# A gated linear-attention, conv-MLP and MLP kernel: keys turned by VectorE and laid out through device memory, residual rows through device memory, a new order in the first stretch

## The chip, the cores and the metric

One Trainium2 chip, one of its cores. The metric is device time in microseconds (us) of one execution. PE is TensorE (PEld its weight loads), DVE VectorE, ACT ScalarE, POOL GpSimd, SP SyncE, which here only issues transfers (its queue is SPq).

## What is computed

```python
# q, k, v, alpha: (4 batches, 8 heads, 768 tokens, 48); alpha in 0.8 .. 1.0
for t in range(S):
    state = alpha[:, :, t, :, None] * state + np.einsum('bhd,bhe->bhde', k[:, :, t], v[:, :, t])
    y[:, :, t] = np.einsum('bhd,bhde->bhe', q[:, :, t], state)
x = y, heads side by side                                   # (4, 768, 384)
h = maximum(x @ w_in, 0)                                    # 384 -> 1024
x = (h * sigmoid(conv3_over_tokens(h))) @ w_out             # -> 384
xn = (x - mean) / sqrt(var + 1e-6) * g_ln
out = x + maximum(xn @ w_ch1, 0) @ w_ch2                    # 384 -> 1536 -> 384
```

All inputs are float32. Each weight and each activation of the MLPs is split into two fp32r parts, so that one product is three matmuls.

## The kernel before

**Tiling.** Attention goes by 24 chunks of 128 tokens (6 in each batch, n = 0 to 23). The MLPs go by 8 windows of 384 tokens (g = 0 to 7). Chunks 0 to 3 and most of the weight splitting lie ahead of the first window, in `lead_in`. Window g works, beside its MLP, on the three chunks A = 4 + 3g, Bc = 5 + 3g and Cc = 6 + 3g, and prepares An = 7 + 3g, the A of the window after it. The last chunk of each batch (n = 5, 11, 17, 23) leads to no state update. After chunk 23 there is none, so window 7 holds MLP work alone.

**A chunk's stages.** "a": the decays are laid channel by token and turned into running products (a scan for each of four pairs of heads, L679), and `ends` keeps the last column (L686). "inv": four reciprocals (L699). "qk": queries and keys are brought channel by token and scaled (for n of 6 and over L711 to L721, whose last instruction releases `hats_done`; the keys lie in the decays' own buffer meanwhile). "sc": PE makes the scores (L839), ACT copies them (L565), POOL masks them (L524). "kt": the scaled keys are needed token by channel for the update, so PE turns them by four transposes (L855) into PSUM and ACT copies them to `k_row` (L569). "out": PE makes the outputs (L870, L880). "upd": PE multiplies `k_row` with the values (L900). "state" and "x": DVE adds to the state (L647, L651), ACT and DVE split the outputs (L573, L729). For n under 6 the inputs come in token by channel and PE turns decays, keys and queries as well (L807, L822, L823). For n of 6 and over they are loaded by four DMAs each (`by_fours`, L414) in pieces from which DVE's 32x32 transposes make the channel-by-token layout.

**A window's stages.** For each of 8 tiles of 128 hidden channels: "hid" (PE, nine matmuls, L920 to L926; ACT copies to `h`, L583, and starts the convolution, L589), "gate" (DVE's two taps L738, ACT's sigmoid L593, DVE's L745, L749, L751), three tiles behind it "proj" (PE, L945 to L950). Then "cx" (the projected rows split, L597, L755), and for each of 12 tiles "z" (PE, L965 to L971; ACT L605, DVE L773) and, three behind it, "proj2" (L994 to L999; the last one L987 to L989). "turn" is DVE's transpose of the residual into `turned` (L761), `move_rows` (L455) lays it out as rows by 16 DMAs within SBUF, "stat" takes the rows' variance (L765 to L770), and "res" scales and adds (L779), after which ACT issues the stores. In the first window "mean" (PE, L1012) and "centre" (DVE, L632) also prepare the six parts of w_ch1, and "piece" splits weights (ACT L550, L554; POOL L512, L517).

**What sets the order.** Each engine runs the same written plan in program order and only waits on semaphores. `beside`, in `window`, says after which MLP stage each attention stage stands; the first window has a table of its own. A z tile f can start when z tile f - 2 has gone through DVE, a proj2 tile f when tile f has, and hid tile f when tile f - 2 has been copied by ACT. SP issues all loads and `move_rows` in one written order, and a wait in it holds back all that stands behind: in window g, `load_decays(Cc)`, `load_values(Bc)`, `move_rows(g)`, `load_keys(Cc)`, then `load_decays(An)`, `load_values(Cc)`, `load_keys(An)`.

```python
("z", 6): [("a", Cc)],
("z", 9): [("qk", Cc)],          # the first window's own table
("proj2", 6): [("a", An)],
("proj2", 7): [("sc", Cc), ("kt", Cc)] + inverses(An),
```

Of the kernel before, what the change touches and what calls it, by code (L numbers as in the profile page):

```python
# [5 lines left out]
ALU = mybir.AluOpType  # L6
# [4 lines left out]
P = 128  # L11
# [4 lines left out]
def gated_attention_conv_mlp_kernel(nc, q, k, v, alpha, w_in, conv_w, w_out, g_ln, w_ch1, w_ch2, out):  # L16
# [53 lines left out]
    def lead_in():  # L70
# [7 lines left out]
        plan = [("keep", 4), ("a", 0)] + inverses(0, 0, 1, 2, 3) + [("qk", 0), ("small", 0), ("a", 1), ("keep", 8)]  # L78
# [19 lines left out]
    def with_pieces(plan):  # L98
# [5 lines left out]
                  ("hid", 7): [("centre", CH1[5])],  # L104
# [14 lines left out]
    def window(g):  # L119
# [22 lines left out]
        def inverses(n):  # L142
            return [("inv", (n, i)) for i in range(NI)]

        beside = {("gate", LAG - 1): [("kt", A)],
                  ("proj", FT1 - LAG): [("a", Bc)],
# [6 lines left out]
                  ("proj2", 2): [("sc", Bc), ("kt", Bc)] + inverses(Cc),  # L153
                  ("proj2", 3): [("out", Bc), ("upd", Bc), ("state", Bc), ("x", Bc)],
                  ("z", 6): [("qk", Cc)],
                  ("proj2", 5): [("a", An)],
                  ("proj2", 6): [("sc", Cc), ("kt", Cc)] + inverses(An),
                  ("proj2", 7): [("out", Cc), ("upd", Cc), ("state", Cc), ("x", Cc)],
                  ("z", 11): [("qk", An)]}
        if g == 0:  # L160
            beside = {("cx", CT - 1): [("qk_turn", A)] + inverses(A)[:2],
                      ("z", 0): inverses(A)[2:3],
                      ("z", 1): inverses(A)[3:] + [("qk_scale", A)],
                      ("z", 3): [("sc", A), ("kt", A)],
                      ("proj2", 1): [("a", Bc)],
                      ("z", 4): [("out", A), ("upd", A), ("state", A), ("x", A)] + inverses(Bc),
                      ("proj2", 3): [("qk", Bc)],
                      ("z", 6): [("a", Cc)],
                      ("proj2", 4): [("sc", Bc), ("kt", Bc)] + inverses(Cc),
                      ("proj2", 5): [("out", Bc), ("upd", Bc), ("state", Bc), ("x", Bc)],  # L170
                      ("z", 9): [("qk", Cc)],
                      ("proj2", 6): [("a", An)],
                      ("proj2", 7): [("sc", Cc), ("kt", Cc)] + inverses(An),
                      ("proj2", 8): [("out", Cc), ("upd", Cc), ("state", Cc), ("x", Cc)],
                      ("z", 11): [("qk", An)]}
# [12 lines left out]
    with ExitStack() as ctx:  # L188
# [17 lines left out]
        ident = sb("ident", [P, P])  # L206

# [98 lines left out]
        k_loaded = [sem(f"k_loaded{i}") for i in range(2)]  # L306
        a_late = sem("a_late")
# [21 lines left out]
        krow_copied = sem("krow_copied")  # L329
        u_done = sem("u_done")  # L330
# [17 lines left out]
        blocks_turned = sem("blocks_turned")  # L348
        rows_moved = sem("rows_moved")
# [21 lines left out]
        def updates_before(n):  # L371
            return (n // NCH) * NUP + n % NCH

# [24 lines left out]
        def _(sp):  # L398


            def by_tokens(into, t, n, loaded):

                u = n % NCH
                to = into[:, 0:HB].rearrange("s (h e) -> s h e", h=H)[:, :, 0:D]
                sp.dma_start(to, t[n // NCH:n // NCH + 1, :, u * P:(u + 1) * P, :].rearrange("b h s d -> s (b h) d")).then_inc(loaded, 16)

# [40 lines left out]
            def move_rows(g):  # L447

                sp.wait_ge(blocks_turned, (g + 1) * CT)
                sp.wait_ge(stored, 16 * rows(g, 0))  # L450
                for i in range(NQ):
                    for j in range(NQ):
                        held = turned[j * Q:(j + 1) * Q, :, :, i * Q:(i + 1) * Q]
                        to = xrows[i * Q:(i + 1) * Q, :, :].rearrange("p j (c q) -> p j c q", c=CT)[:, :, :, j * Q:(j + 1) * Q]
                        sp.dma_start(to, held).then_inc(rows_moved, 16)  # L455

            load_decays(0)
# [16 lines left out]
            for n in range(AHEAD + 2, NCHUNK):  # L474
# [584 lines left out]
```

## Time and profile before

| | us |
|---|---|
| runs shown (3): median | 649.28 |
| runs shown: lowest to highest | 647.94 to 649.66 |
| the profiled execution's own time | 649.31 |
| its span in the trace | 647.5 |
| PE busy in it | 627.6 |
| DVE busy in it | 519.2 |
| ACT busy, POOL busy | 228.3, 82.8 |
| mean granted TensorE clock, as a share of full speed | 0.992 |

The span is the first to the last recorded instruction. The execution's own time is 1.8 us longer, for what lies around it. Times in the rows are from the span's start. "Busy" of PE has modelled ends, so a busy PE can still stand still for a moment.

### The profile page before, as it was taken

To read this page: it belongs to the slowest core of one execution; us is meant where nothing else is said; L and a number is where in the kernel's file an instruction comes from. 1 tells how busy PE (TensorE), PEld (TensorE's weight loads), DVE (VectorE), ACT (ScalarE), POOL (GpSimd) and SP (SyncE) were. 2 spreads that over 40 slices of the span, in tenths; PEclk is the share of its full clock that TensorE was granted. 3 is DMA by queue.
4 is the path that set the end of the run, shared out by engine and by line. 5 is a ranking of instruction groups with operands and counts; after the bars stand their busy time and mean duration, and the time that the engine had idled before them with its cause. 6 is when DMAs were issued, how large, how long until landed. Compare 5 with 4: busy or idle time off the path is not lost.

```text
span 647.5 us, 12752 instructions
## 1 busy us (share of the span) xinstructions
PE 627.6 (97%) x5077; PEld 600.7 (93%) x5077; DVE 519.2 (80%) x965; ACT 228.3 (35%) x452; POOL 82.8 (13%) x111
## 2 busy tenths in 40 slices
PE   7999998799999999999999999999999999999998
PEld 6789897699999999999999999999999999999897
DVE  6989867789988899779988899779997899239513
ACT  2563533144321642234322443225422343215310
POOL 2840444100001000010001000010000100010001
PEclk9999999699999999999999999999999999999999
DMA  9970124320262112630153202630135201110021
GB/s 233 313 200 2 24 59 103 86 86 8 52 153 64 58 37 38 162 97 1 44 111 93 86 20 44 157 112 2 38 62 147 85 2 24 28 37 1 6 32 37
DMA packets 123237, 47.65 MB, mean 74 GB/s; under 512 B 86799, under 2 KB 122410, under 8 KB 123178
## 3 DMA queue, kind: packets, MB, share of 16 engines
q1 hardware_dynamic: 113696, 34.23, 23.6%
q10 hardware_dynamic: 9482, 12.60, 5.6%
q8 instruction: 40, 0.66, 0.4%
q14 instruction: 19, 0.16, 0.1%
HBM read 37.37 MB, written 4.72 MB: 65 GB/s over the span
## 4 chain that ended last, share of the span: by engine, by line
PE 75%; DVE 16%; issue 3%; SPq 2%; ACT 2%; ACTq 1%; DMA 1%; POOL 0%; DVEq 0%; POOLq 0%
PE bank L965 8%; PE bank L966 7%; PE bank L971 7%; PE bank L994 7%; PE bank L999 7%; PE bank L995 7%; DVE cv L738 4%; PE bank L945 4%; PE bank L950 4%; PE bank L946 3%; PE bank L839 3%; PE bank L870 3%; PE bank L920 2%; PE bank L926 2%; PE bank L921 2%
## 5 line engine op out<-in xcount | busy, mean ns | idle before, releaser
L605 ACT ACTIVATE g_hi<-bank 128x384 fp32r<-128x384 f32 x96 | 47.6, 496 | 176.0 <-PE bank L971 176.0
L965 PE MATMUL bank<-x_hi,w_ch_hi 128*128 128x384 f32 x288 | 100.9, 350 | 1.1 <-ACT x_hi L597 0.6
L966 PE MATMUL bank<-x_hi,w_ch_lo 128*128 128x384 f32 x288 | 97.0, 337 | 0.0
L738 DVE SCALAR_TENSOR_TENSOR cv<-h,small_t,cv 128x384 f32<-128x384 f32 x128 | 78.2, 615 | 19.9 <-ACT cv L589 12.8
L773 DVE SCALAR_TENSOR_TENSOR g_lo<-bank,g_hi 128x384 fp32r<-128x384 f32 x96 | 52.0, 543 | 49.3 <-ACT g_hi L605 48.7
L994 PE MATMUL bank<-w_ch_hi,g_hi 128*128 128x384 f32 x264 | 88.6, 335 | 0.0
L995 PE MATMUL bank<-w_ch_lo,g_hi 128*128 128x384 f32 x264 | 88.3, 334 | 0.0
L524 POOL TENSOR_SCALAR_AFFINE_SELECT sc<-sc 128x512 f32<-128x512 f32 x48 | 31.2, 673 | 377.4 <-ACT sc L565 377.4
L699 DVE RECIPROCAL k_main<-decay 128x128 f32<-128x128 f32 x88 | 75.3, 908 | 4.4 <-PE bank L855 4.4
L945 PE MATMUL bank<-g_hi,w_out_hi 128*128 128x384 f32 x192 | 66.9, 348 | 2.3 <-DVE g_hi L749 1.8
L971 PE MATMUL bank<-x_lo,w_ch_hi 128*128 128x384 f32 x288 | 66.0, 337 | 0.0
L920 PE MATMUL bank<-xt_hi,w_in_hi 128*128 128x386 f32 x192 | 65.3, 340 | 0.1
L921 PE MATMUL bank<-xt_hi,w_in_lo 128*128 128x386 f32 x192 | 65.1, 339 | 0.0
L946 PE MATMUL bank<-g_hi,w_out_lo 128*128 128x384 f32 x192 | 64.5, 336 | 0.0
L583 ACT ACTIVATE h<-bank 128x385 f32<-128x385 f32 x64 | 31.1, 486 | 82.3 <-PE bank L926 41.8
L999 PE MATMUL bank<-w_ch_hi,g_lo 128*128 128x384 f32 x264 | 60.0, 335 | 0.0
L965 PEld LDWEIGHTS bank<-x_hi,w_ch_hi 128*128 128x128 f32 x288 | 54.5, 189 | 4.0 <-ACT x_hi L597 0.9
L966 PEld LDWEIGHTS bank<-x_hi,w_ch_lo 128*128 128x128 f32 x288 | 54.6, 190 | 0.0
L971 PEld LDWEIGHTS bank<-x_lo,w_ch_hi 128*128 128x128 f32 x288 | 51.8, 189 | 0.2
L994 PEld LDWEIGHTS bank<-w_ch_hi,g_hi 128*128 128x128 f32 x264 | 49.7, 188 | 0.1
L995 PEld LDWEIGHTS bank<-w_ch_lo,g_hi 128*128 128x128 f32 x264 | 49.7, 188 | 0.0
L999 PEld LDWEIGHTS bank<-w_ch_hi,g_lo 128*128 128x128 f32 x264 | 47.0, 188 | 0.0
(116 smaller groups left out, 1128.3 us busy)
## 6 DMA issues: line engine op xcount, KB each, us to landing
a_in<-in_alpha_dram SPq DMA_DIRECT2D x72, 96.0 KB, 2.4
q_in<-in_q_dram SPq DMA_DIRECT2D x72, 96.0 KB, 2.4
k_in<-in_k_dram SPq DMA_DIRECT2D x72, 96.0 KB, 2.4
loaded<-in_moe_w_ch_dram ACTq DMA_DIRECT2D x12, 384.0 KB, 6.3
scratch<-scratch SPq DMA_DIRECT2D x128, 36.0 KB, 2.0
out_dram<-scratch ACTq DMA_DIRECT2D x24, 192.0 KB, 2.5
v_in<-in_v_dram SPq DMA_DIRECT2D x22, 192.0 KB, 2.8
loaded<-in_moe_w_in_dram ACTq DMA_DIRECT2D x6, 256.0 KB, 5.5
```

Source lines behind the costliest of these rows:

```text
L699: nc.vector.reciprocal(k_hat(u)[:, cols], decay[u % 2][:, cols]).then_inc(inv_done, 1)
L738: nc.vector.scalar_tensor_tensor(out=cv[:, n % LAG, :], in0=h[:, tiles1(g, n) % NH, w + tap:w + tap + W], scalar=taps[:, tap, n:n + 1], in ...
L920: pe.matmul(dst, hi[:, wcols], xt_hi[:, c, o:o + WH], start=c == 0, stop=False)
L921: pe.matmul(dst, lo[:, wcols], xt_hi[:, c, o:o + WH], start=False, stop=False)
L945: pe.matmul(ps_acc[c][:, 0:W], hi[:, wcols], g_hi[:, f % LAG, :], start=f == 0, stop=False)
L946: pe.matmul(ps_acc[c][:, 0:W], lo[:, wcols], g_hi[:, f % LAG, :], start=False, stop=False)
L965: pe.matmul(dst, hi[:, wcols], x2_hi[:, c, :], start=c == 0, stop=False)
L966: pe.matmul(dst, lo[:, wcols], x2_hi[:, c, :], start=False, stop=False)
L971: ins = pe.matmul(dst, hi[:, wcols], x2_lo[:, c, :], start=False, stop=c == CT - 1)
L994: pe.matmul(ps_acc[j][:, 0:C], part, hi[:, wcols], start=f == 0, stop=False)
L995: pe.matmul(ps_acc[j][:, 0:C], part, lo[:, wcols], start=False, stop=False)
L999: ins = pe.matmul(ps_acc[j][:, 0:C], part, hi[:, wcols], start=False, stop=False)
```

## The change

Six edits. (1) Ahead of chunk 0 the decays come by two DMAs of four heads each, and a new stage "a_first" turns and scans the first half. Two of the four filler matmuls stand before it and two after. (2) For chunks of 6 and over "kt" is gone from PE and ACT: DVE turns the scaled keys by 32x32 blocks right behind `hats_done`, SP writes them to a scratch in device memory by one DMA and reads them back into `k_row` by four DMAs of 128-byte pieces. (3) The residual rows go the same way: one DMA out, four back, in place of 16 within SBUF. (4) The first window's table of attention stages is laid anew, and in the other windows "out", "upd", "state" and "x" of Bc and Cc stand one proj2 later. (5) `ends` is made by two instructions, each with one tensor input. (6) The centring of the last part of w_ch1 stands behind gate 7 in place of hid 7.

```diff
-        plan = [("keep", 4), ("a", 0)] + inverses(0, 0, 1, 2, 3) + [("qk", 0), ...
+        plan = [("keep", 2), ("a_first", 0)] + inverses(0, 0, 1) + [("keep", 2), ("a", 0)] + inverses(0, 2, 3) + [("qk", 0), ...
...
-                  ("hid", 7): [("centre", CH1[5])],
+                  ("gate", 7): [("centre", CH1[5])],
...
-        beside = {("gate", LAG - 1): [("kt", A)],
-                  ("proj", FT1 - LAG): [("a", Bc)],
+        beside = {("proj", FT1 - LAG): [("a", Bc)],
...
-                  ("proj2", 2): [("sc", Bc), ("kt", Bc)] + inverses(Cc),
-                  ("proj2", 3): [("out", Bc), ("upd", Bc), ("state", Bc), ("x", Bc)],
+                  ("proj2", 2): [("sc", Bc)] + inverses(Cc),
+                  ("proj2", 4): [("out", Bc), ("upd", Bc), ("state", Bc), ("x", Bc)],
...
-                  ("proj2", 6): [("sc", Cc), ("kt", Cc)] + inverses(An),
-                  ("proj2", 7): [("out", Cc), ("upd", Cc), ("state", Cc), ("x", Cc)],
+                  ("proj2", 6): [("sc", Cc)] + inverses(An),
+                  ("proj2", 8): [("out", Cc), ("upd", Cc), ("state", Cc), ("x", Cc)],
...
+            beside = {("cx", CT - 1): [("qk_turn", A)] + inverses(A)[:1],
+                      ("z", 0): inverses(A)[1:2],
+                      ("z", 1): inverses(A)[2:] + [("qk_scale", A), ("a", Bc)],
+                      ("z", 3): [("sc", A), ("kt", A)] + inverses(Bc)[:2],
+                      ("proj2", 1): [("out", A), ("upd", A), ("state", A), ("x", A)],
+                      ("z", 4): inverses(Bc)[2:],
+                      ("proj2", 2): [("qk", Bc)],
+                      ("z", 5): [("a", Cc)],
+                      ("proj2", 3): [("sc", Bc), ("kt", Bc)],
+                      ("z", 6): inverses(Cc),
+                      ("proj2", 4): [("out", Bc), ("upd", Bc), ("state", Bc), ("x", Bc)],
+                      ("z", 7): [("qk", Cc)],
+                      ("z", 8): [("a", An)],
+                      ("proj2", 6): [("sc", Cc), ("kt", Cc)],
+                      ("z", 9): inverses(An),
+                      ("proj2", 9): [("out", Cc), ("upd", Cc), ("state", Cc), ("x", Cc)],
                       ("z", 11): [("qk", An)]}
...
+            def send_keys(n):
+                if n >= EARLY and has_update(n):
+                    m = updates_before(n) - KT_EARLY
+                    sp.wait_ge(keys_turned, m + 1)
+                    sp.wait_ge(krow_moved, 16 * NQ * m)
+                    sp.dma_start(key_blocks[:, :], decay[n % 2][:, :]).then_inc(keys_out, 16)
+            def fetch_keys(n):
+                if n >= EARLY and has_update(n):
+                    m = updates_before(n) - KT_EARLY
+                    sp.wait_ge(u_done, updates_before(n))
+                    sp.wait_ge(keys_out, 16 * (m + 1))
+                    for i in range(NQ):
+                        held = key_blocks.rearrange("(j t) (p i c) -> i t p j c", j=NQ, i=NQ, c=Q)[i]
+                        to = k_row[i * Q:(i + 1) * Q, :].rearrange("t (p j c) -> t p j c", p=NP, j=NQ)
+                        sp.dma_start(to, held).then_inc(krow_moved, 16)
...
                 load_values(n)
+                if beside_rows:
+                    send_rows(g)
+                send_keys(n)
                 if n + 1 < NCHUNK:
                     load_keys(n + 1)
+                fetch_keys(n)
+                if beside_rows:
+                    fetch_rows(g)
...
-                        nc.vector.tensor_tensor(ends[:, n % 3, :, :], last, own[:, :]...broadcast_to([P, NP, 2]), ALU.mult)
+                        for i in range(2):
+                            ins = nc.vector.tensor_scalar(ends[:, n % 3, :, i:i + 1], last, own[:, i:i + 1], None, ALU.mult)
...
+                            if has_update(n):
+                                dve.wait_ge(hats_done, n + 1)
+                                nc.vector.transpose(keys[:, :], k_hat(n)[:, :]).then_inc(keys_turned, 1)
...
                     ps_g = banks(n)[2]
-                    pe.wait_ge(krow_copied, updates_before(n) + 1)
+                    pe.wait_ge(krow_copied, copies_before(n + 1))
+                    pe.wait_ge(krow_moved, moves_before(n + 1))
```

## Rows read from the trace of the kernel before

**Rows 1.** The page: PE's busy time, DVE's slices, the granted clock's slices.
```profile
PE 627.6 (97%) x5077; PEld 600.7 (93%) x5077; DVE 519.2 (80%) x965; ACT 228.3 (35%) x452; POOL 82.8 (13%) x111
...
DVE  6989867789988899779988899779997899239513
...
PEclk9999999699999999999999999999999999999999
```

**Rows 2.** PE's waits, whole span: total us, times, longest us.
```profile
PE bank L839 <- DVE k_main L721: 7.2, 1, 7.2
```

**Rows 3.** SP's queue, 80 to 122 us: start us, us, what it issues.
```profile
89.52 11.43 SPq L455 DMA_DIRECT2D scratch<-scratch  x16
...
105.01 1.81 SPq L414 DMA_DIRECT2D a_in<-in_alpha_dram  x4
```

**Rows 4.** DVE's timeline, first window, with the idle time before.
```profile
110.10 1.10 DVE L674 STREAM_TRANSPOSE decay<-a_in 128x512 f32<-128x512 f32 x1 [3.23 <-DMA a_in<-in_alpha_dram]
...
116.84 0.75 DVE L721 SCALAR_TENSOR_TENSOR k_main<-decay,own_keys,k_main 128x512 f32<-128x512 f32 x1
```

**Rows 5.** Busy time by stretch: PE, PEld, DVE, ACT, POOL, then granted clock, DMA.
```profile
117.65:123.45 5.80, 5.80 (x30) 5.58 (x31) 2.58 (x4) 1.65 (x3) 1.22 (x2) 0.50 0.55 151
```

**Rows 6.** DVE's key transposes as a group; PE's four transposes in the chain.
```profile
L719 DVE STREAM_TRANSPOSE decay<-k_in 128x512 f32<-128x512 f32 x18 | 19.7, 1092 | 2.6 <-DMA k_in<-in_k_dram 1.0
...
177.02 0.59 PE bank L855 x4
```

**Rows 7.** Timelines where window 1 meets window 2: DVE, ACT, DVE, PE.
```profile
209.27 1.66 DVE L779 SCALAR_TENSOR_TENSOR scratch<-bank,rstd,scratch 128x384 f32<-128x384 f32 x3
...
211.41 0.49 ACT L583 ACTIVATE h<-bank 128x385 f32<-128x385 f32 x1 [6.35 <-DVE scratch L779]
...
215.68 0.36 DVE L749 CAST g_hi<-cv 128x384 fp32r<-128x384 f32 x1
...
216.09 0.44 PE L945 MATMUL bank<-g_hi,w_out_hi 128*128 128x384 f32 x1
```

**Rows 8.** Window 1, chunk 8's keys and update: DVE, ACT, SP, the chain.
```profile
174.51 0.75 DVE L721 SCALAR_TENSOR_TENSOR k_main<-decay,own_keys,k_main 128x512 f32<-128x512 f32 x1
...
191.04 0.49 ACT L605 ACTIVATE g_hi<-bank 128x384 fp32r<-128x384 f32 x1 [2.63 <-PE bank L971]
...
184.60 1.85 SPq L414 DMA_DIRECT2D k_in<-in_k_dram  x4
...
182.40 0.60 PE bank L900 x16
```

**Rows 9.** DMA issues by tile: count, KB each, median us to landing.
```profile
scratch<-scratch SPq DMA_DIRECT2D x128, 36.0 KB, 2.0
out_dram<-scratch ACTq DMA_DIRECT2D x24, 192.0 KB, 2.5
v_in<-in_v_dram SPq DMA_DIRECT2D x22, 192.0 KB, 2.8
```

**Rows 10.** The chain's first pieces; landing of the first decay load, issued at 0.8.
```profile
2.75 2.08 PE bank L1019 x8
4.82 0.87 PE bank L807 x4
5.79 0.74 DVE decay L679 x2
...
DMA to landing us min/median/max: 2.8/2.8/2.8
```

**Rows 11.** `ends`: all 24 (ns least, median, most); timelines of DVE and POOL.
```profile
L686 DVE TENSOR_TENSOR ends<-decay,own x24: 166/167/1732, 7.2 to 537.5; 128x8 f32<-128x8 f32 x24
...
37.60 1.73 DVE L686 TENSOR_TENSOR ends<-decay,own 128x8 f32<-128x8 f32 x1
...
37.48 1.82 POOL L517 TENSOR_TENSOR w_out_lo<-loaded,w_out_hi 128x768 fp32r<-128x768 f32 x1 [0.49 <-ACT w_out_hi L554]
```

**Rows 12.** PE's timeline at the last proj of the first window.
```profile
70.08 0.44 PE L945 MATMUL bank<-g_hi,w_out_hi 128*128 128x384 f32 x1 [0.94 <-DVE g_hi L749]
```

More of the change, by code:

```diff
@@ L664, in run @@
                         nc.vector.tensor_scalar(shares[:, :], gain, 1.0 / C, None, ALU.mult).then_inc(shares_done, 1)
+                    elif what == "a_first":
+                        dve.wait_ge(a_half, 1)
+                        for p in range(NP // 2):
+                            cols = slice(p * P, (p + 1) * P)
+                            ins = nc.vector.tensor_tensor_scan(out=decay[0][:, cols], data0=banks(1)[0][:, cols], data1=ident[:, :],
+                                                               initial=1.0, op0=ALU.mult, op1=ALU.bypass)
+                        ins.then_inc(decay_half, 1)
                     elif what == "a":
@@ L676, in run @@
                             steps = decay[n % 2]
-                        for p in range(NP):
+                        for p in range(NP // 2 if n == 0 else 0, NP):
                             cols = slice(p * P, (p + 1) * P)
@@ L795, in _, with a_first_half @@
         def _(pe):
+            def a_first_half(g, n):
+                pe.wait_ge(a_first, 16)
+                for p in range(NP // 2):
+                    ins = pe.transpose(banks(1)[0][:, p * P:(p + 1) * P], a_early[0][:, p * P:(p + 1) * P], ident[:, :])
+                ins.then_inc(a_half, 1)
             def a(g, n):
@@ L803, in a @@
                     pe.wait_ge(decay_done, before + 1)
-                    pe.wait_ge(krow_copied, updates_before(before + 1))
+                    if n == AHEAD + 2:
+                        pe.wait_ge(centred, CT * (F2 // CW))
+                    else:
+                        pe.wait_ge(krow_copied, updates_before(before + 1))
                 ps_e = banks(n)[0]
-                for p in range(NP):
+                for p in range(NP // 2 if n == 0 else 0, NP):
                     ins = pe.transpose(ps_e[:, p * P:(p + 1) * P], a_early[a_slot(n)][:, p * P:(p + 1) * P], ident[:, :])
@@ L1025, in run @@
             def run(g, plan):
-                stages = {"small": turn_small, "a": a, "qk": qk, "qk_turn": qk, "sc": scores, "kt": turn_keys, "out": outputs, "upd": update, "hid": hid, "proj": proj,
+                stages = {"small": turn_small, "a_first": a_first_half, "a": a, "qk": qk, "qk_turn": qk, "sc": scores, "kt": turn_keys, "out": outputs, "upd": update, "hid": hid, "proj": proj,
                           "z": z, "proj2": proj2, "mean": mean, "keep": keep_busy}
```

91 lines of the change are left out of this document (54 added, 37 removed).

## The prediction

> **What bounds the kernel now.** First the page: PE is busy 627.6 of 647.5 us, DVE 519.2, in most slices eight or nine tenths [rows 1]. So time is won where PE stands still or runs slowly, or by taking work off PE, and lost where DVE's next result comes late. One slice shows a lower clock. PE's waits explain it: one of 7.2 us, on the scaled keys (L721), is nearly half of all that PE waits [rows 2]. Read back from there: DVE ends L721 at 117.6, having stood 3.2 us before L674 for decays that landed at 110.1 [rows 4]. SP issued those (`load_decays(7)`) at 105.0 to 106.8, because `move_rows(0)` had held its queue from 89.5 to 100.9 with 16 DMAs, 0.7 us each, and chunk 6's eight loads came after it [rows 3]. "a" of chunk 7 stands ahead of "qk" of chunk 6 in the first window's table, and so chunk 6 waits for chunk 7's decays. PE then works from 117.65 to 123.45 at half the clock, 1.2 GHz [rows 5]. Elsewhere PE works through, but where two windows meet DVE sets the pace: "res" starts at 209.27, as soon as "qk" of An is done, ACT's first copy of the next window at 211.41, `g_hi` is ready at 216.04, and PE's proj 0 starts at 216.09 [rows 7].
>
> A measurement of this kernel can tell about 0.3% (2 us) from no change. The sum is made against the profiled execution's own 649.31 us (span 647.5 and 1.8 around it), practically the median of 649.28.
>
> **The parts.**
>
> *First window, new table.* "qk" of chunk 6 now stands two z tiles earlier and ahead of "a" of chunk 7. SP's queue has 5 DMAs for the rows in place of 16, and only the first of them ahead of chunk 6's loads. So the stop of 7.2 us should go, and the 5.8 us at half the clock hold work that takes 2.9 at the full one [rows 2, 5]: 10.1 us. What is late next: I walked the new table with the old durations. PE reaches "sc" of chunk 6 just as its keys are scaled (0 to 1 us of waiting, 0.2 taken). "kt" of chunk 6 goes from PE, 0.6 us [rows 6]. The keys' transpose of chunk 7 is new ahead of "res", 1.1 us (below). Together -10.1 - 0.6 + 0.2 + 1.1 = **-9.4**; bounds -4 (a new wait of half the old one and part of the slow stretch) and -11.
>
> *Keys turned by DVE: the 9 chunks of the z stretches.* 15 chunks of 6 and over have an update. For Bc and Cc (6, 8, 9, 12, 14, 15, 18, 20, 21) "kt" lay between PE's other work, 0.59 us each [rows 6]. Chunk 6 is counted above; eight remain: **-4.7**. ACT's copy costs nothing, it has idle time on both sides. DVE pays 1.1 us more for each (the shape and form of L719, [rows 6]). It lies behind `hats_done`, so "sc" is not held, but all later DVE work of the window is. In window 1 DVE's tiles then reach PE 0 to 0.3 us late, no more, because a z tile looks only at the tile two before it.
>
> *The 6 A chunks (7, 10, 13, 16, 19, 22).* Their "qk" is the last thing DVE does before "res". "res" and all that hangs on it (ACT's copy, two taps, sigmoid, `g_hi`) come 1.1 us later, and nothing in this chain has slack: PE starts proj 0 0.05 us after `g_hi` is ready [rows 7]. The four transposes that go from PE here stood right ahead of proj 0, that is, in this very wait. So each of these borders costs 1.1 us and gives nothing back. One border is in the first window's sum; five remain: **+5.5**. Below: 0, if "res" found its rows late anyway; above +1.3 each.
>
> *The way through device memory, windows 1, 3 and 5 (chunks 8, 14, 20).* Scaled keys are ready at 175.2 [rows 8], turned at 176.3. Then SP: one DMA out (0.7 us to issue), eight loads of chunk 9 that now stand ahead of the fetch (two times 1.9 us, [rows 8]), four fetches (0.7 each, as the 16 of [rows 3], which also have three inner dimensions), and the landing of the last. SBUF to SBUF with 128-byte pieces lands in 2.0, values out of device memory in 2.8 [rows 9]; 2.4 taken. That is 176.3 + 0.7 + 3.8 + 2.8 + 2.4 = 186.0. The write has landed long before (stores take 2.5). PE's "upd" of chunk 8, at 182.4 before, moves one z and one proj2 back (3.12, the sum of ACT's work and idle of one tile) and a "kt" forward: 182.4 + 3.1 - 0.6 = 184.9 [rows 8]. So 1.1 us are lost, of them about 0.2 as late tiles ahead of it and 0.9 as a wait, three times: **+3.3**. Bounds: 0 (issue at 0.45 as these loads have, landing in 2.0) to 2.5 each. Behind PE's wait stands the next z; behind SP's wait for the turned keys stand chunk 9's loads, which still come earlier than before, since 16 row DMAs no longer precede them. For Cc, and for An, several tiles lie between, and I count no wait.
> The Trainium skill, DMA: Bandwidth & Descriptors, section "Why small descriptors are slow (HBM only)", has short pieces costly out of device memory and not within SBUF. By it the new fetches would be slower than the row moves; taken at 1 us more for each of the three chunks, my estimate, the sum would end 3 us higher. The row on the values speaks for a smaller price: pieces of 192 bytes land in 2.8 us against 2.0.
>
> *Residual rows.* 5 DMAs for 16, the reads issued behind chunk Cc's loads. "stat" comes eight tiles after "turn", so the rows have over 20 us: **0**, as long as SP's queue isn't blocked for that long.
>
> *First stretch.* DVE is the bound there from its first scan at 5.79. PE starts the transposes at 4.82, behind four filler matmuls (8 records, 2.08 us), though the whole load had landed at 3.6 [rows 10]. With two of them ahead, half the transposes start at 3.8 and end at 4.2: the scan 1.45 us earlier, less 0.1 for two more waits: **-1.35**. Bounds: 0 (if inputs of a later chunk arrive too late to use it, since one more DMA stands ahead of them) and -1.6. If the first half landed no sooner than the whole, this would still hold, as 3.6 is before 3.8.
>
> *`ends`.* Mostly 0.17 us, once 1.73, beside a subtraction of POOL that ended at the same time, 39.3 [rows 11]. Two instructions for one cost about 0.1 us more in each of 24 chunks, hidden by slack in most. Net **-0.3**, between +1 and -0.9.
> By the Trainium skill, GPSIMD Engine Reference, "Specifications", the SBUF interfaces are shared with VectorE, with contention for instructions with two SBUF inputs or in a two-port mode. The 1.73 agrees with it; the new form has one tensor input, and by that rule is freed from such waits only if it does not run in that mode.
>
> *Centring behind gate 7.* PE's wait of 0.94 before the last proj of the first window [rows 12] comes from `g_hi` held back by the centring; the sigmoid ahead of it stays. **-0.5**, between 0 and -0.9.
>
> Sum: -9.4 - 4.7 + 5.5 + 3.3 - 1.35 - 0.3 - 0.5 = -7.45, so 641.9 us.
>
> **Rivals.**
> - *Fetches late by more than a stop can bear (slower).* Place: "upd" of the nine Bc and Cc chunks, for which SP must first issue eight loads. Price: where PE stands for 4 us or more, the clock may fall too, as in [rows 2, 5], with 2.9 us on top. For: the way is two transfers in series behind a crowded queue. Against: landings of 2.0 to 2.8 [rows 9]. It outweighs the gain from 7.45 / 9 = 0.8 us more for each of nine; at 3 us of waiting for the three Bc (0.9 is in the sum) and 1.5 us for the six Cc it gives 641.9 + 6.3 + 9 = 657.2. Chance 0.06.
> - *DVE becomes the bound of the z stretches.* DVE is at eight to nine tenths [rows 1], and 16.4 us (15 times 1.09) are added. If the nine transposes of Bc and Cc reach PE in full as well, the sum loses 9 x 1.1: 651.8. If half of them do, 646.9. Against: a tile has two stages of slack. Chance 0.1 for 645 to 652.
> - *The first window's wait moves.* "qk" of chunk 6 or its update waits on SP's new order; half of the 10.1 comes back: 647.0. The Trainium skill's rule on short pieces (above) would lead here and to the first rival. Chance 0.12.
> - *The borders cost nothing and the fetches are in time.* 641.9 - 5.5 - 3.3 = 633.1; more likely part of it, 633 to 637.5. Against: the chain of [rows 7]. Chance 0.12.
> - *The forecast itself*, 637.5 to 645.5: chance 0.6.
>
> **Numbers.** Time 641.9. The range takes in the forecast's own, most of the two middle rivals and part of the better one: 635.5 to 647.5. Slower by over 0.3% (above 651.2): 0.06 of the first rival and 0.02 of the second, 0.08. Within 0.3% (647.3 to 651.2): 0.07, from the second and third. Faster: 0.85.
>
> **What would show it.** Right: no wait of PE over 3 us, no slice with a clock under nine tenths after the start; the first scan near 4.3; 17 to 18 us of added DVE transposes, on `decay<-k_main`; at each border of windows a transpose between L721 and "res", and waits of PE of about 1 us in hid 2 or proj 0; waits of L900 on the fetch, three of about 0.9. Wrong: a wait of L900 in many windows, or waits of L965 on L773 (DVE as bound); a clock below full in the z stretches; borders without waits, which would make the kernel faster than I say.

## The result and the profile after

The changed kernel takes 646.23 us (median of 5 runs, 645.2 to 647.25) against 649.28: ratio 0.9954, interval 0.9937 to 0.9971. The gain is 3.05 us where 7.4 were forecast: the time lies within the stated 635.5 to 647.5, but the gain is less than half of the forecast one. The profiled execution takes 646.32 us, its span 644.6; by spans the gain is 2.9.

The page of the changed kernel: busy time, DVE's slices, granted clock's slices.

```profile
PE 621.4 (96%) x5017; PEld 591.9 (92%) x5017; DVE 539.3 (84%) x1004; ACT 221.3 (34%) x437; POOL 82.8 (13%) x111
...
DVE  7999899989987999889998899979999899249513
...
PEclk9999999989999999999999999999999999999999
```

PE has 6.2 us less to do, DVE 20.1 more: 10.7 of them are the 15 transposes of scaled keys (the prediction had 16.4), and 7.9 are `ends`, busy for 15.8 us against 7.9. The slice at six tenths of [rows 1], 113 to 129 us, is full now. The slice behind it, 129 to 145 us, was full and stands at eight. PE's waits (us in total, times, longest):

```profile
PE bank L1035 <- DVE g_hi L829: 4.7, 8, 0.7
PE bank L1010 <- ACT h L642: 4.2, 6, 2.5
PE bank L1109 <- POOL ident L554: 2.8, 1, 2.8
PE bank L913 <- DMA scratch<-in_q_dram: 1.5, 1, 1.5
PE bank L930 <- DVE k_main L797: 1.1, 1, 1.1
PE bank L898 <- DMA h<-in_alpha_dram: 1.0, 1, 1.0
PE bank L990 <- DMA k_row<-key_blocks: 1.0, 1, 1.0
```

The wait of 7.2 us on the scaled keys [rows 2] is one of 1.1. New are 4.2 us on `h`, at the borders of windows, of which one wait has 2.5; and two on inputs of the first stretch. Dated by PE's first matmul of proj 0, z 0 and the next hid 0 of each window, the time went like this (before, after, us):

```
                               before   after   difference   forecast
start to proj 0 of window 0     47.68   48.40     +0.72       -1.65
proj 0 to z 0, window 0         24.92   24.39     -0.53       -0.5
z 0 to hid 0, window 0          60.65   50.89     -9.76       -10.5
first border, hid 0 to proj 0    7.08   10.50     +3.42       +1.1
all from there to the end                         +3.17       +4.1
```

The second, third and last row come within 1 us of the forecast. The first and the fourth fail, by 2.4 and 2.3 us. Here is the first border, DVE's timeline of the changed kernel (start, us, idle before in brackets):

```profile
107.33 0.75 DVE L797 SCALAR_TENSOR_TENSOR k_main<-decay,own_keys,k_main 128x512 f32<-128x512 f32 x1
108.11 0.71 DVE L802 STREAM_TRANSPOSE decay<-k_main 128x512 f32<-128x512 f32 x1
...
112.28 2.01 DVE L755 TENSOR_SCALAR ends<-decay,own 128x4 f32<-128x4 f32 x2
...
125.28 0.71 DVE L802 STREAM_TRANSPOSE decay<-k_main 128x512 f32<-128x512 f32 x1
125.91 0.52 DVE L713 TENSOR_TENSOR state<-bank,ends 128x384 f32<-128x384 f32 x1
126.36 0.54 DVE L809 TENSOR_TENSOR xt_lo<-bank,xt_hi 128x384 fp32r<-128x384 f32 x1
126.82 1.65 DVE L859 SCALAR_TENSOR_TENSOR scratch<-bank,rstd,scratch 128x384 f32<-128x384 f32 x3
```

The scaled keys of chunk 6 are ready at 108.1, in place of 117.6. From 103 us DVE does not pause until 128.5. Chunk 7's keys, their turn, chunk 6's "state" and "x" all stand ahead of "res", which starts at 126.82, 3.1 us after PE began hid 0 (123.68); before the change the two came 0.2 us apart. Beside DVE at 112.28 ran a subtraction of POOL, and the pair for `ends` ended 0.02 us behind it:

```profile
112.43 1.84 POOL L576 TENSOR_TENSOR w_ch_lo<-loaded,w_ch_hi 128x768 fp32r<-128x768 f32 x1 [1.09 <-ACT w_ch_hi L613]
```

In the kernel before, DVE had pauses in this stretch:

```profile
120.87 3.39 DVE L699 RECIPROCAL k_main<-decay 128x128 f32<-128x128 f32 x4 [3.28 <-PE bank L855]
...
127.31 0.56 DVE L654 TENSOR_TENSOR state<-bank,ends 128x384 f32<-128x384 f32 x1
...
129.29 0.56 DVE L773 SCALAR_TENSOR_TENSOR g_lo<-bank,g_hi 128x384 fp32r<-128x384 f32 x1 [0.96 <-ACT g_hi L605]
...
133.47 1.66 DVE L779 SCALAR_TENSOR_TENSOR scratch<-bank,rstd,scratch 128x384 f32<-128x384 f32 x3
```

The first of them is DVE waiting for PE's transposes of chunk 6, which PE made behind its stop and at half the clock. Now that stop is gone, and "a" of chunk 7, which stood ahead of the keys of chunk 6, stands behind them (109.19 to 114.29) and fills the pauses. PE of the changed kernel at hid 2, and the stretch behind it (columns as in [rows 5]):

```profile
129.56 0.69 PE L1010 MATMUL bank<-xt_hi,w_in_hi 128*128 128x386 f32 x1 [2.50 <-ACT h L642]
```

```profile
129.50:132.60 3.10, 3.04 (x10) 3.04 (x11) 2.20 (x4) 2.14 (x5) 0.00 (x0) 0.51 0.93 285
```

A stop of 2.50 us and then 3.1 us at about half the clock (1.2 GHz), which hold work that takes 1.6 at the full one: another 1.5. At a later border, the counterpart of [rows 7]: DVE, DVE, PE.

```profile
203.93 0.71 DVE L802 STREAM_TRANSPOSE decay<-k_main 128x512 f32<-128x512 f32 x1
204.56 1.62 DVE L859 SCALAR_TENSOR_TENSOR scratch<-bank,rstd,scratch 128x384 f32<-128x384 f32 x3
...
211.43 0.45 PE L1035 MATMUL bank<-g_hi,w_out_hi 128*128 128x384 f32 x1 [0.69 <-DVE g_hi L829]
```

From hid 0 to proj 0 it is 7.84 us here against 7.05 before. The mechanism is the forecast one, and the price is smaller: this transpose takes 0.71 us and not the 1.09 of L719. It differs from L719 in that both its sides are contiguous; no run tests whether that is the reason.

The first stretch. DVE's `ends` of the changed kernel, and POOL beside the last of them, as in [rows 11]:

```profile
26.79 0.71 DVE L755 TENSOR_SCALAR ends<-decay,own 128x4 f32<-128x4 f32 x2
...
37.87 3.50 DVE L755 TENSOR_SCALAR ends<-decay,own 128x4 f32<-128x4 f32 x2
```

```profile
37.73 1.83 POOL L576 TENSOR_TENSOR w_out_lo<-loaded,w_out_hi 128x768 fp32r<-128x768 f32 x1 [0.49 <-ACT w_out_hi L613]
39.52 1.83 POOL L576 TENSOR_TENSOR w_ch_lo<-loaded,w_ch_hi 128x768 fp32r<-128x768 f32 x1
```

The pair ends at 41.37, POOL's second subtraction at 41.35. So each of the two instructions was held for one of POOL's, where the single instruction had been held once at this place, 1.73.

### The profile page after: what moved, and what is told of

It is laid out like the page before. It is cut to its first block, busy times and chain, and to the rows that moved or that the text cites. A ratio compares the mean times of both kernels' runs of the same rounds, so it can differ in the third digit from the quotient of the medians.

```text
span 644.6 us, 12689 instructions
## 1 busy us (share of the span) xinstructions
PE 621.4 (96%) x5017; PEld 591.9 (92%) x5017; DVE 539.3 (84%) x1004; ACT 221.3 (34%) x437; POOL 82.8 (13%) x111
## 4 chain that ended last, share of the span: by engine, by line
PE 56%; DVE 31%; issue 6%; ACT 3%; DMA 2%; SPq 2%; ACTq 0%; DVEq 0%
PE bank L1055 7%; PE bank L1061 6%; PE bank L1056 6%; DVE cv L818 6%; PE bank L1089 5%; PE bank L1084 5%; PE bank L1085 5%; DVE cv L825 3%; PE bank L1035 3%; PE bank L930 3%; PE bank L959 2%; PE bank L1040 2%; PE bank L1036 2%; DVE g_lo L831 2%; DVE g_hi L829 2%
```

## The experiments

Each kernel is the changed one with the edit shown, 5 rounds. Ratios are to the kernel before in the same job (649.78, 648.89 and 649.14 us in the three jobs). The changed kernel ran in a job of its own, beside 649.28 and with ratio 0.9954; differences to its 646.23 us are of medians, and where the ratios give another size it is said. "Border" is PE's hid 0 to proj 0.

**`ends` by one instruction again.**

```diff
-                        for i in range(2):
-                            ins = nc.vector.tensor_scalar(ends[:, n % 3, :, i:i + 1], last, own[:, i:i + 1], None, ALU.mult)
+                        nc.vector.tensor_tensor(ends[:, n % 3, :, :], last, ...)
```

> The changed kernel with edit 5 undone: `ends` is again one instruction with two tensor inputs. Theory (two small instructions meet POOL's weight subtractions twice): in the changed kernel the pair of chunk 4 took 3.50 us and that of chunk 7 2.01; with one instruction they take at most 1.8 and 0.2, so that PE's first proj starts 0.7 to 1.7 us earlier than its 48.4, the first window's `res` 1.5 to 2 us earlier, and the time is 643 to 645 (646.2 before the undoing). Rival (what the pair waits for is only met by the next instruction with two inputs, which waits in its place): both places move by under 0.5 us and the time stays within 646.2 +- 0.6.

Measured: 643.85 us (642.58 to 644.5), ratio 0.9900 (0.9881 to 0.9919): 2.4 us less than the changed kernel, 3.5 by the ratios. z 0 to hid 0 is the same (50.86); the first border falls from 10.50 to 8.27, the longest wait on `h` to 0.8, and the clock stays full. proj 0 starts at 47.95, 0.45 earlier and not the 0.7 or more of the theory; the time is in its range. So the edit forecast at -0.3 costs at least 2.4, most of it at a border that DVE reaches late.

**First alpha whole again.** Edit 1 is taken out, the pair for `ends` kept.

```diff
+        plan = [("keep", 4), ("a", 0)] + inverses(0, 0, 1, 2, 3) + [("qk", 0), ...
...
```

> The changed kernel with edit 1 undone: the first decays come in one load and are turned behind four filler matmuls. Theory (the first stretch is held by the arrival of its inputs, so the scan's early start is given back by chunk 2): DVE's first scan goes back from 4.5 to 5.8 us, but PE's first proj moves by no more than 0.4 us and the time by no more than 0.5 (645.7 to 646.7). Rival (the prediction's step: DVE alone sets the pace there): PE's first proj comes 1.3 us later, 49.7, and the time is 647.5.

Measured: 648.13 us (646.0 to 651.51, 12 runs), ratio 0.9982 (0.9964 to 1.0). By medians the halves would be worth 1.9 us, against my theory; but the runs spread over 5.5 us, and the intervals of this kernel and the changed one overlap. The profiled execution took 651.36, one of three near 651.4, the three with a mean granted clock of 0.992. In it proj 0 starts at 54.16, 5.8 us later than in the changed kernel's, which neither theory nor rival has. DVE and then PE in it:

```profile
30.98 2.16 DVE L710 TENSOR_TENSOR state<-state,ends 128x384 f32<-128x384 f32 x1
...
33.86 0.45 PE L907 MATMUL bank<-ident,scratch 128*128 128x128 f32 x1 [3.47 <-DVE xt_lo L805]
```

This instruction of "state" takes 0.56 us in the changed kernel; here two subtractions of POOL ran from 30.92 to 34.81. PE stopped for 3.47 us where the changed kernel has 0.68, and the granted clock was 0.50 to 0.51 (1.2 GHz) from 33.8 to 40.0. So part of the spread is a stop of this kind, and this kernel alone can't price the halves. The kernel with both edits 1 and 5 out, below, was made for that.

**Chunk 6's state and low half of x behind "res".**

```diff
-                      ("proj2", 9): [("out", Cc), ("upd", Cc), ("state", Cc), ("x", Cc)],
+                      ("proj2", 9): [("out", Cc), ("upd", Cc), ("x_hi", Cc)],
+                      ("res", TPW - 1): [("state", Cc), ("x_lo", Cc)]}
```

> The changed kernel, but in the first window DVE does `state` and the low part of `x` of chunk 6 behind `res` in place of ahead of it (the ACT part of `x` stays). Theory (at the end of the first window DVE is behind, without a pause for 25 us, and `res` comes late for ACT and PE): `res` of that window starts 0.9 us earlier than 126.8, PE's stop before hid 2 shrinks from 2.5 us to about 1.6, the slow stretch behind it stays or goes (1.5 us more if it goes): 644 to 645.4. Rival (PE's stop there comes from its own order): no move, 646.2.

Measured: 646.09 us (644.97 to 647.08), ratio 0.9941 (0.9923 to 0.9959). The border went to 9.12, with a longest wait of 1.6 and no slow stretch, as the theory has it; but the time misses the theory's 644 to 645.4, and the interval overlaps that of the changed kernel. In the profiled execution proj 0 starts at 50.07, 1.7 later, which takes the border's 1.4 away. In the last experiment, beside the other repairs, the edit is seen without that.

**The turn of An's keys behind "res".** A stage of its own, "flip", stands behind "qk" for Bc and Cc as changed, and behind "res" for An.

```diff
+                    if what == "qk" and n != An:
+                        plan.append(("flip", n))
+        if An < NCHUNK:
+            plan.append(("flip", An))
...
```

> The changed kernel, but the transpose of An's scaled keys (L802, 0.63 to 0.71 us) stands behind `res` in place of ahead of it, at all six borders. Theory (the chain `res`, ACT's copy, taps, sigmoid, `g_hi` has no slack, and DVE stands idle for 1.7 us right behind `res`): each border gives back 0.6 to 0.7 us, 3.8 to 4.2 in all, PE's waits for `h` and `g_hi` (8.9 us in all) fall under 5, and the time is 642 to 642.6. Rival (the borders are set by something else, such as ACT's issue of the stores): under 0.2 us each, time over 645.

Measured: 640.91 us (640.63 to 642.41), ratio 0.9865 (0.9844 to 0.9887), 5.3 less than the changed kernel (5.8 by the ratios), more than the theory's 3.8 to 4.2. Its DVE at the second border:

```profile
202.28 1.66 DVE L863 SCALAR_TENSOR_TENSOR scratch<-bank,rstd,scratch 128x384 f32<-128x384 f32 x3
203.86 0.70 DVE L806 STREAM_TRANSPOSE decay<-k_main 128x512 f32<-128x512 f32 x1
```

"res" is 0.7 earlier against L801, DVE then stands idle before the taps anyway, and the transpose costs nothing there. The steps from proj 0 to proj 0 of windows 2 to 5 are 73.58, 75.50, 73.57, 75.52 against 74.37, 76.24, 74.33, 76.33: 0.74 to 0.81 each. In window 1 it is 1.77, as the wait of 1.0 on a fetch went with it. The first border falls to 9.24, with the clock full.

**Keys turned by TensorE again** (edit 2 out).

```diff
+        beside = {("gate", LAG - 1): [("kt", A)],
...
+                  ("proj2", 2): [("sc", Bc), ("kt", Bc)] + inverses(Cc),
+                  ("proj2", 6): [("sc", Cc), ("kt", Cc)] + inverses(An),
```

> Edit 2 undone: TensorE transposes the scaled keys of every chunk and ScalarE copies them; the rest of the change stays. By the marks of the two traces, four transposes of TensorE in a z stretch cost 0.41 us (the z tile after them starts 14.19 us behind the scores against 13.78), not 0.59, and VectorE's turn costs 0.76 at each of six borders, 1.0 once where PE waits for a fetch, and about 0.7 in late tiles; the first border also has its stop of 2.5 us and slow clock from VectorE being 3 us behind. Theory: + 9 x 0.41 - 6 x 0.76 - 1.7 - 1 to 2 at the first border = -3 to -4, so 642.5 to 644 against 646.2 of the changed kernel; steps of windows as in the kernel before (73.6 to 75.6) and no wait on k_row. The terms of the prediction (9 x 0.59 - 6 x 1.1 - 3 x 1.1) give -4.6: 641.6. Rival: the way by VectorE pays as a whole, because what it takes off TensorE is more than what the borders lose; then this kernel is slower than the changed one, 647.5 or more.

Measured: 641.1 us (640.4 to 641.59), ratio 0.9878 (0.9863 to 0.9893): 5.1 us less than the changed kernel, beyond the theory's 3 to 4, near the 4.6 of the prediction's terms. The first border is 6.85, the steps of windows 1 and 2 75.75 and 74.12 where the kernel before has 75.76 and 74.14, so the later place of "out" to "x" in these windows costs nothing. The step of window 3 is 76.82 against 75.76, with ACT's copy late at the border behind it; the cause of that stays open. So edit 2, as it stands, is a loss of 5 us; with An's turn behind "res" it is worth nothing more (640.91).

**Rows moved within SBUF again** (edit 3 out, the keys' fetches kept).

```diff
+                for i in range(NQ):
+                    for j in range(NQ):
+                        held = turned[j * Q:(j + 1) * Q, :, :, i * Q:(i + 1) * Q]
...
+                        sp.dma_start(to, held).then_inc(rows_moved, 16)
```

> Edit 3 undone: the residual rows are moved within SBUF by 16 DMAs again, issued before chunk Cc's loads; the new table of the first window stays, and the keys go through device memory as changed. The question is which of the two took the 7.2 us stop away. Theory (both were needed): SP is held from about 89 to 101 us as before, chunk 6's queries and keys land 2.5 to 4 us after VectorE would take them, its scaled keys are ready near 111 in place of 108, and PE stops 3.5 to 4 us ahead of the scores of chunk 6 in place of 1.06, perhaps with a slow stretch behind it: 3 to 5 us more in the z stretch of the first window, 649 to 651 in all, also as the fetches of keys in windows 1, 3 and 5 stand behind 16 issues. Rival (the new order alone did it, as the step of the prediction on the first window would also allow): z stretch of the first window within 1 us of 50.9 and the time within 1.5 of 646.2.

Measured: 673.7 us (671.59 to 676.98), ratio 1.0378. Both theories fail. z 0 to hid 0 of the first window is 50.88, as if nothing had happened there: SP issued the 16 from 87.8 to 98.5, chunk 6's loads by 102.5, and DVE took the keys at 106.3. So the first stop is not the rows'. The time went in windows 1, 3 and 5, whose steps are 84.85, 84.51 and 85.76 against 77.25, 76.24 and 76.33. PE's wait, SP's queue of window 1, and PE there:

```profile
PE bank L991 <- DMA k_row<-key_blocks: 20.0, 4, 6.6
```

```profile
165.23 10.44 SPq L502 DMA_DIRECT2D scratch<-scratch  x16
175.77 0.55 SPq L481 DMA_DIRECT2D key_blocks<-decay  x1
176.41 1.82 SPq L442 DMA_DIRECT2D q_in<-in_q_dram  x4
178.28 2.52 SPq L442 DMA_DIRECT2D k_in<-in_k_dram  x4
180.90 2.61 SPq L492 DMA_DIRECT2D k_row<-key_blocks  x4
```

```profile
185.76 1.10 PE L991 MATMUL bank<-v_in,k_row 128*64 128x48 f32 x16 [6.07 <-DMA k_row<-key_blocks]
...
187.28 0.52 PE L1057 MATMUL bank<-x_hi,w_ch_lo 128*128 128x384 f32 x1
```

The matmuls behind each stop run at 0.52 us in place of 0.34. This is the prediction's first rival (fetches late by more than a stop can bear), and edit 3 is what keeps it away: the way of the keys can't be had without that of the rows.

**The first window's old table** (with its two waits of PE), the rest as changed.

```diff
...
+                      ("z", 9): [("qk", Cc)],
+                      ("proj2", 6): [("a", An)],
+                      ("proj2", 7): [("sc", Cc), ("kt", Cc)] + inverses(An),
+                      ("proj2", 8): [("out", Cc), ("upd", Cc), ("state", Cc), ("x", Cc)],
...
```

> The first window's table of the kernel before, the rest of the change kept (rows and keys through device memory, halves, the pair for the ends). Theory: with SP's queue free, chunk 7's decays land near 104, so VectorE's pause of 3.2 us on them goes, but scaled keys of chunk 6 still stand behind chunk 7's decays and their scans, and PE's stop shrinks from 7.2 to 3.5 to 4 only, with some slow clock: z stretch of the first window 54.5 to 57.5 against 50.9, and the first border falls from 10.5 to 7.8 to 9, since VectorE has no state and x behind it. Time 647.5 to 650. Rival: the queue was all of it, and the new table only brought the crowd at the border: z stretch 51 to 52.5, border under 9, time 643 to 645.5, faster than the changed kernel.

Measured: 654.3 us (652.03 to 655.62), ratio 1.0077 (1.0056 to 1.0099), 8.1 more than the changed kernel. Theory and rival both fail: 647.5 to 650 and 643 to 645.5 were expected. DVE and PE in the first window of this kernel:

```profile
108.86 1.10 DVE L740 STREAM_TRANSPOSE decay<-a_in 128x512 f32<-128x512 f32 x1 [1.43 <-DMA a_in<-in_alpha_dram]
109.99 2.93 DVE L745 TENSOR_TENSOR_SCAN decay<-decay,ident 128x128 f32<-128x128 f32 x4
...
116.70 0.75 DVE L795 SCALAR_TENSOR_TENSOR k_main<-decay,own_keys,k_main 128x512 f32<-128x512 f32 x1
```

```profile
117.50 2.08 PE L925 MATMUL bank<-q_hat,k_main 64*128 64x128 f32 x16 [6.50 <-DVE k_main L795]
```

DVE's pause on chunk 7's decays halves (3.23 to 1.43), its scans lie beside POOL (2.93 in place of 2.03), and the stop is 6.5. The z stretch takes 61.25 and the border 7.85. So SP's freer queue gave next to nothing, and the order did it all: what stood ahead of "qk" of chunk 6 was not only a late load but "a" of chunk 7 itself, over 4 us of DVE's work.

**Both together: `ends` by one instruction and the late flip.**

```diff
+                        nc.vector.tensor_tensor(ends[:, n % 3, :, :], last, ...)
...
+            plan.append(("flip", An))
```

> Two of the earlier edits together: the ends by one instruction, and chunk An's keys turned behind the residual rows. Theory: the gains add (2.4 and 5.3 us by the medians of one job) save what both take off the first border (10.5 to 8.3 and to 9.2, of which 7.1 is the floor): 646.2 - 2.4 - 5.3 + 1 = 639.5, between 638.5 and 640.5; first border 7.3 to 8. Rival: both gains are the same one, the stop at the first border: then not below 640.5.

Measured: 639.31 us (638.81 to 639.55), ratio 0.985 (0.9834 to 0.9866), first border 7.43. The gains add up to 6.9 of 7.7 us, within the theory's range; by the ratios it is 6.8 of 9.3, so more of the two gains may be shared than the medians say. PE waits 2.0 us on fetches here, in two places.

**Keys by TensorE and rows within SBUF** (edits 2 and 3 out).

```diff
+        beside = {("gate", LAG - 1): [("kt", A)],
...
+                        sp.dma_start(to, held).then_inc(rows_moved, 16)
```

> Edits 2 and 3 undone: keys turned by TensorE, and the rows moved within SBUF by 16 DMAs; of the change the tables, the halves, the pair for the ends and the centring stay. With the rows alone back (673.7), PE stood over 6 us for the fetched keys in windows 1, 3 and 5, and nothing changed in the first window; with the keys alone back the time was 641.1. Theory: the device-memory way of the rows is worth something only because the fetch of keys stands behind it in SP's queue; without that fetch it is worth nothing: 641.1 +- 1, z stretch of the first window within 0.5 of 51.3. Rival (the prediction's step, by which SP's free queue is part of what takes the first stop away): chunk 7's or 8's inputs come late, 3 us or more: 644 or above.

Measured: 642.39 us (642.15 to 642.85), ratio 0.9893 (0.9874 to 0.9913), z stretch 51.26, all its steps within 0.8 of those with edit 3 kept. Without the fetches, the device-memory way of the rows is worth 1.0 us by ratio (0.9893 against 0.9878) with intervals that overlap. The time misses the theory's 641.1 +- 1 by 0.3, the z stretch is as it has it, and the rival's 644 or above is excluded.

**Edits 1 and 5 out.**

```diff
+        plan = [("keep", 4), ("a", 0)] + inverses(0, 0, 1, 2, 3) + [("qk", 0), ...
...
+                        nc.vector.tensor_tensor(ends[:, n % 3, :, :], last, ...)
```

> Edits 1 and 5 undone: the first alpha whole, and the ends by one instruction. It is to be read beside the kernel with edit 5 alone undone (643.85 beside 649.78 of the kernel before, ratio 0.9900) and takes the ends' waits for POOL out of the comparison of edit 1. If the halves are worth the 1.35 us of the prediction or the 1.9 by the medians of the run with edit 1 alone undone: 645.2 to 645.8, ratio 0.992 to 0.993, and proj 0 at 48.7 to 49.5 against 47.95. If chunk 1's and 2's inputs hold the stretch (theory): at most 0.5 more than 643.85, ratio under 0.991, proj 0 within 0.5 of 47.95.

Measured: 642.92 us (642.52 to 643.72), ratio 0.9904 (0.9884 to 0.9924) beside 0.9900 with the halves kept, proj 0 at 47.35. The halves are worth nothing, with the single instruction for `ends`. DVE of this kernel, and then of the one with the halves and the single instruction; in a third fence the latter's POOL:

```profile
24.88 0.67 DVE L779 TENSOR_TENSOR k_main<-bank,k_main 128x512 f32<-128x512 f32 x1
25.48 1.35 DVE L747 TENSOR_TENSOR_SCAN decay<-bank,ident 128x128 f32<-128x128 f32 x4
26.86 0.17 DVE L754 TENSOR_TENSOR ends<-decay,own 128x8 f32<-128x8 f32 x1
...
36.23 1.36 DVE L747 TENSOR_TENSOR_SCAN decay<-bank,ident 128x128 f32<-128x128 f32 x4 [0.33 <-PE bank L891]
```

```profile
24.22 0.68 DVE L783 TENSOR_TENSOR k_main<-bank,k_main 128x512 f32<-128x512 f32 x1
24.81 1.36 DVE L747 TENSOR_TENSOR_SCAN decay<-bank,ident 128x128 f32<-128x128 f32 x4
26.21 1.28 DVE L754 TENSOR_TENSOR ends<-decay,own 128x8 f32<-128x8 f32 x1
...
36.86 1.37 DVE L747 TENSOR_TENSOR_SCAN decay<-bank,ident 128x128 f32<-128x128 f32 x4 [0.33 <-PE bank L897]
```

```profile
25.63 1.83 POOL L576 TENSOR_TENSOR w_out_lo<-loaded,w_out_hi 128x768 fp32r<-128x768 f32 x1
```

With the halves the first scan starts at 4.51 in place of 5.79; of these 1.3 us, 0.7 are left at 24 us; there `ends` meets a subtraction of POOL's that lasts to 27.46 and is held to 27.49, 1.28 in place of 0.17, and by 36 us the kernel with the halves is 0.6 behind.

**Edits 2 and 5 out.**

```diff
+        beside = {("gate", LAG - 1): [("kt", A)],
...
+                        nc.vector.tensor_tensor(ends[:, n % 3, :, :], last, ...)
```

> Edits 2 and 5 undone: keys turned by TensorE, the ends by one instruction. Edit 5 undone alone gained 2.4, of which about 0.5 to 1 in the first stretch and 2.2 at the first border; with edit 2 undone the border's stop is gone already (6.85 from hid 0 to proj 0). Theory: only the first stretch's part is left to gain, 1 to 1.5: 639.6 to 640.2, proj 0 of the first window at 47.4 to 48. Rival: slow pairs beside POOL cost in the z stretches as well, the gains add in full: 638.7 or less.

Measured: 640.73 us (640.01 to 641.46), ratio 0.9867 (0.9845 to 0.989). The theory wanted 639.6 to 640.2: no gain that can be told from the 0.9878 with the pair. In the profiled execution PE waits 1.7 for chunk 3's alpha in the first stretch, and proj 0 starts at 49.15; what the single instruction saves there goes to inputs. With the earlier ones this makes a square (us, ratio):

```
                      pair for ends        one instruction
keys by VectorE      646.23  0.9954        643.85  0.9900
keys by TensorE      641.10  0.9878        640.73  0.9867
```

The pair costs 2.4 us by medians where DVE is late at the first border (3.5 by the ratios), and 0.4 where it is not (0.7 by the ratios, with intervals that overlap).

**All three repairs**: `ends` by one instruction, the late flip, and chunk 6's state and x_lo behind "res".

```diff
+                        nc.vector.tensor_tensor(ends[:, n % 3, :, :], last, ...)
...
+            plan.append(("flip", An))
...
+                      ("res", TPW - 1): [("state", Cc), ("x_lo", Cc)]}
```

> The ends by one instruction, chunk An's keys turned behind the residual rows, and chunk 6's state and low half of x behind the residual rows in the first window too. With the first two the first border is 7.43 us, 0.35 above the floor of 7.08 that the kernel before has at other borders. Theory: nothing is left there, so the third edit gives 0.4 at most: 638.9 to 639.6. Rival: state and x of chunk 6 still press on the z stretch: 638 or less.

Measured: 638.11 us (637.16 to 638.92), ratio 0.983 (0.9808 to 0.9852), with a first border of 6.85 (7.43 without the third) and 0.8 us of waits on fetches (2.0). The time lies nearer the rival's than the theory's; the interval overlaps that of the kernel with two repairs. This kernel beats both, by 11 us and by 8.

## Why the prediction was wrong

**First window, the stop: right in size, and one of its two causes is none.** It was put down to the order and the late decays together, and the new table took 9.8 us of the 10.5 forecast. But of the two causes only the order counts: the old table with the free queue still stops for 6.5 us, the new one with the crowded queue for 1.1.

**First window, the border: the step that failed.** I wrote "the keys' transpose of chunk 7 is new ahead of 'res', 1.1 us". Measured: 3.4. I had walked PE through the new table and not DVE to its end. The new order takes away PE's stop, and with it the 3.28 us that DVE stood waiting for PE, and it puts "a" of chunk 7 behind the keys of chunk 6. So DVE has no pause left from 103 to 128.5, and all that stands ahead of "res" delays it. The pair for `ends` was held beside POOL (2.01 at 112.28, where 0.36 is the time alone), and the turn of two chunks' keys adds 1.4: together the 3.1 us by which "res" comes late. "state" and "x" of chunk 6 (0.9 us in the timeline above) stood ahead of "res" in the old table too, and are only one more piece that can be taken out of the way. Nothing of this costs until DVE is late, and then it costs in full: a stop of 2.5 and 1.5 through the clock, where the prediction's first rival reckoned with a slow clock for stops of 4 us and more. Each piece taken away alone (`ends`: border 8.27; state and x_lo: 9.12; the turn: 9.24; all keys by TensorE: 6.85) takes the slow stretch away. That the parts were costed one by one, each against slack that they share, is the error.

**`ends`: the term forecast at -0.3 measured +2.4** beside the other edits and +0.4 where DVE is in time. Most of the 2.4 is the same loss at the first border, seen from its other side. The bound above was +1, and too low. I took the second instruction at its 0.1 us and not at the wait of 1.7 that it can meet as the first does. The row that I had [rows 11] was the price of one such wait, and not the only one: of the 24 of the kernel before, one more took 0.90 us (at 19.29) and six 0.41 to 0.52, beside POOL's work too.
The Trainium skill's GPSIMD Engine Reference, "Specifications", puts the contention on instructions with two SBUF inputs or in a two-port mode. The new instruction has one tensor input and was held twice in 3.50 us; by that page it would have to run in such a mode, which no run here shows.

**First stretch: -1.35 forecast for the halves, 0 measured** (0.9904 without, 0.9900 with). The first scan came 1.28 earlier as forecast, 0.7 us of it was left at the third chunk, and then a wait beside POOL took it. In the changed kernel itself inputs took the lead first: there PE waits 1.0 us for decays and 1.5 for queries, and the third chunk's keys are scaled at 24.80 against 24.88 before. Inputs too late are what the prediction gave for its bound of 0. In the pair's presence one comparison gives 1.9 in favour of the halves; its runs spread so widely, a held "state" and a slow clock in one of them, that I leave this open.

**Keys by VectorE: the sum met by luck.** Forecast: -4.7 and -0.6 gained, +5.5 and +1.1 at borders, +3.3 for the fetches: +4.6. Measured by undoing it: +5.1. The borders cost 0.79 each and not 1.1, as the transpose takes 0.71 us; four transposes of TensorE gave back 0.41 of the 0.59 forecast (the z tile right behind a chunk's scores starts 1.50 us after them with the transposes, 1.09 without). With 1.0 for the fetches that is -3.7 + 4.7 + 1.0 = 2.0; the 2.9 that the first border loses beyond its 0.79 (10.50 against 6.85 with the keys by TensorE) were in no term, and bring the sum back to 4.9. The fetches were walked well where they were late at all: with the window's start 6.15 us earlier, landing was forecast at 179.85, and PE's update started at 180.36, having waited 0.99:

```profile
180.36 0.67 PE L990 MATMUL bank<-v_in,k_row 128*64 128x48 f32 x16 [0.99 <-DMA k_row<-key_blocks]
...
k_row<-key_blocks SPq DMA_DIRECT2D x60, 64.0 KB, 2.7
```

but only in window 1; in windows 3 and 5 the data were there. In the other kernels that have these fetches and edit 3 the wait is between nothing (late flip) and 2.0 us in all (both together; old table), so its price hangs on what else moves. By the Trainium skill's rule on short pieces out of device memory (DMA: Bandwidth & Descriptors, "Why small descriptors are slow (HBM only)") I had the sum 3 us higher; these pieces of 128 bytes land in 2.7 us against 2.0 within SBUF and 2.4 taken. The trace agrees in direction; the price is 0.3 us over the 2.4 taken, and of the 0.7 over the row moves some may be their size (36 KB against 64).

**Residual rows at 0: right beside the other edits** (1.0 at most alone), with a condition that its term named for the rows alone, and its first rival for the keys: SP's queue must be free for the fetches, or 27 us are lost.

**Centring: right**, 0.53 for 0.5 by the marks of the two traces; no run takes this edit out alone. **Rivals:** "the first window's wait moves" gave 647.0, near the time measured, but by SP's order. A wait did move, from the scores to the border, and DVE brought it.

## What to carry to other kernels

Cost an engine's edits together at each place where its slack ends (here "res"), not one by one against the slack that they share; and ask of work placed ahead of such a place whether anything needs it before. An edit that only adds short instructions on an engine adds as many chances to be held beside another, and time won early in a stretch can be lost to a wait that it now meets. A transfer's way through a shared queue is only as fast as what stands ahead of it: two edits may depend on each other and be worth nothing, or cost 27 us, alone.

## What the runs showed of the hardware beyond expectation

- DVE instructions of 128x4 or 128x8 elements, 0.1 to 0.2 us long, were held until a running 128x768 subtraction of POOL ended, up to 1.87 us each, whether they have one tensor input or two. Scans were slower there too: one of 128x128 has a median of 0.40 us and at most 1.28 in the changed kernel, and four in the first window took 3.01 in place of about 1.4.
- PE's clock after stops: granted 0.51 for 3.1 us behind a stop of 2.50 in the changed kernel, 0.50 to 0.51 for 6.2 us behind one of 3.47 (first alpha whole), and matmuls at 0.52 for 0.34 us until 5.3 us after the end of stops of 6.07 and 6.50. Behind stops of 1.7 and 1.6 us at the same border (late flip; late state) it stayed at 1.00.
- A DVE transpose of 128x512 by 32x32 blocks takes 0.71 us with contiguous sides, where those of queries, keys and decays, with both sides in pieces, take 1.09.
